# Routing slots relaid onto 128 partitions through DRAM, in an attention, mixture-of-experts and feed-forward kernel

### What is the reference?

```python
# attention: q, k, v are (8 batches, 8 heads, 576, 64); keys and values pooled by 8 to 72
k_p = k.reshape(B, H, Sp, pool, D).mean(axis=3)
v_p = v.reshape(B, H, Sp, pool, D).mean(axis=3)
attn = softmax(scale * np.matmul(q, k_p.transpose(0, 1, 3, 2)))
attn_out = np.matmul(attn, v_p)
x = attn_out.transpose(0, 2, 1, 3).reshape(B * S, H * D)      # 4608 x 512
# mixture of 8 experts, each token to its best two
noisy_logits = x @ w_gate + np.log1p(np.exp(x @ w_noise)) * noise
top2 = np.argpartition(-noisy_logits, 2, axis=1)[:, :2]
top2_w = softmax(of the two logits)
for e in range(E):
    for k in range(2):
        mask = top2[:, k] == e
        out[mask] += top2_w[mask, k, None] * (np.maximum(x[mask] @ w1[e], 0.0) @ w2[e])
# feed-forward
h = x @ w_in
out = (h - np.tanh(h)) @ w_out
```

### Which lines change?

The places of a batch go to DRAM (`slot_flat`) and come back on 128 partitions by 9 (`slot_w`, two buffers), so that nine indirect DMAs of 128 rows replace twelve of 96; the row numbers are relaid once, for all batches. GpSimd's four accumulating loads of a batch all stand ahead of its scatters. VectorE's wait for the scatters of the batch before becomes a wait for the store of its slots. The batch loops of the engines are written out. In the last batch VectorE waits for `rows_a` at the fifth head and no more at the second. The first increment of `y_sent`, for which ScalarE waits ahead of an eviction, stands at the start of GpSimd's program. SyncE loads `rows_all` ahead of the next expert's weights.

```diff
--- before.py
+++ after.py
@@ -73,6 +73,9 @@
 
     PAD = NB // 2
     x_rows = nc.dram_tensor("x_rows", (PAD + N, DM), f32).ap()
+    WAY = 2 * S // 128
+    slot_flat = nc.dram_tensor("slot_flat", (B, 2 * S), i32).ap()
+    row_flat = nc.dram_tensor("row_flat", (B, 2 * S), i32).ap()
     slot_row = nc.dram_tensor("slot_row", (E * CAP, 1), i32).ap()
     y_rows = nc.dram_tensor("y_rows", (2 * PAD + 2 * N, DM), f32).ap()
     tok_w = [nc.dram_tensor(f"tok_w{i}", (N,), f32).ap() for i in range(2)]
@@ -129,7 +132,8 @@
         slot_n, slot_r, slot_c, slot_i = (sb(n, [TP, 2, TT], i32, c=a_ctx) for n in ("slot_n", "slot_r", "slot_c", "slot_i"))
         wt = [sb(f"wt{i}", [TP, TT], c=a_ctx) for i in range(2)]
         row_all = sb("row_all", [TP, B, 2 * TT], i32, c=a_ctx)
-        row_id = sb("row_id", [TP, 2 * TT], i32, c=a_ctx)
+        row_w = sb("row_w", [128, B, WAY], i32, c=a_ctx)
+        slot_w = [sb(f"slot_w{i}", [128, WAY], i32, c=a_ctx) for i in range(2)]
         tri_f = sb("tri_f", [TP, TP], c=a_ctx)
         tri = sb("tri", [TP, TP], bf16, c=a_ctx)
         ones = sb("ones", [TP, TP], bf16, c=a_ctx)
@@ -196,7 +200,8 @@
 
 
         consts, dve_consts, loads0 = sem("consts"), sem("dve_consts"), sem("loads0")
-        zeroed = sem("zeroed")
+        zeroed, row_flat_out, row_w_in = sem("zeroed"), sem("row_flat_out"), sem("row_w_in")
+        slot_out, slot_in = sem("slot_out"), [sem(f"slot_in{i}") for i in range(2)]
         q_in = [sem(f"q_in{i}") for i in range(PAIRS)]
         k_in = [sem(f"k_in{i}") for i in range(2)]
         v_in = [sem(f"v_in{i}") for i in range(2)]
@@ -240,13 +245,6 @@
 
             eng.sem_inc(settled, 1)
 
-        def batches(eng, body):
-
-            body(0)
-            with eng.Fori(1, B - 1) as b:
-                body(b)
-            body(B - 1)
-
         POOL_CONSTS, DVE_CONSTS = 9, 9
 
         def is_first(b):
@@ -299,6 +297,10 @@
         def quarter(h, f):
 
             return h[:, 4 * f:4 * f + 4, 0:128]
+
+        def landed(b, i):
+
+            return 16 * (((b + 1) * WAY + 1 - i) // 2)
 
         block = ctx.enter_context(nc.Block())
 
@@ -354,8 +356,19 @@
                     sp.dma_start(x_v[:, bass.ds(b, 1), :, u * D:(u + 1) * D].rearrange("p o t d -> p (o t) d"),
                                  x_sb[:, :, u, 0:D]).then_inc(x_out[p], 16)
 
+            def store_slots(b):
+                sp.wait_ge(routed, b + 1)
+                sp.dma_start(slot_flat[b:b + 1, :].rearrange("o (p k) -> p (o k)", k=2 * TT),
+                             slot_i[:, :, :].rearrange("p i t -> p (i t)")).then_inc(slot_out, 16)
+
+            def load_slots(b):
+                sp.wait_ge(slot_out, 16 * (b + 1))
+                if b >= 2:
+                    for i in range(2):
+                        sp.wait_ge(scattered[i], landed(b - 2, i))
+                sp.dma_start(slot_w[b % 2][:, :], slot_flat[b:b + 1, :].rearrange("o (p n) -> p (o n)", n=WAY)).then_inc(slot_in[b % 2], 16)
+
             def store_route(b):
-                sp.wait_ge(routed, b + 1)
                 for i in range(2):
                     sp.dma_start(tw_v[i][:, bass.ds(b, 1), :], wt[i][:, :].rearrange("p (o t) -> p o t", o=1)
                                  ).then_inc(route_out, 16)
@@ -370,9 +383,12 @@
                     load_v(b + 1, 1)
                     load_q(b + 1, 1)
                 if not (isinstance(b, int) and b < 2):
+                    store_slots(b - 2)
                     store_route(b - 2)
                 if not is_first(b):
                     store_x(b - 1, 3)
+                if not (isinstance(b, int) and b < 2):
+                    load_slots(b - 2)
                 if not is_last(b):
                     load_q(b + 1, 2)
                 if ahead:
@@ -385,25 +401,29 @@
 
             body(0, ahead=True)
             body(1, ahead=True)
-            with sp.Fori(2, B - 2) as b:
+            for b in range(2, B - 2):
                 body(b, ahead=True)
             body(B - 2)
             for c in range(2, NCH):
                 sp.wait_ge(split_lo, 4 * (c - 1))
                 load_w(c, w_src(0, c))
             body(B - 1)
+            store_slots(B - 2)
             store_x(B - 1, 2)
+            load_slots(B - 2)
             store_x(B - 1, 3)
             store_route(B - 2)
+            store_slots(B - 1)
+            load_slots(B - 1)
             store_route(B - 1)
 
+            sp.wait_ge(counted, 1)
+            for i in range(2):
+                sp.wait_ge(scattered[i], landed(B - 1, i))
+            sp.dma_start(rows_all[:, 0:COLS], slot_row.rearrange("(p n) o -> p (n o)", n=COLS)).then_inc(rows_in, 16)
             for c in range(2):
                 sp.wait_ge(split_lo, 4 * (c + 3))
                 load_w(c, w_src(1, c))
-            sp.wait_ge(counted, 1)
-            for i in range(2):
-                sp.wait_ge(scattered[i], 16 * TT * B)
-            sp.dma_start(rows_all[:, 0:COLS], slot_row.rearrange("(p n) o -> p (n o)", n=COLS)).then_inc(rows_in, 16)
             sp.wait_ge(route_out, 32 * B)
             for i in range(2):
                 sp.dma_start(c_w[i][:, :], tok_w[i].rearrange("(p t) -> p t", t=TC)).then_inc(c_w_in, 16)
@@ -479,6 +499,7 @@
             pool.affine_select(out=tri_f[:, :], in_=tri_f[:, :], compare_op=ALU.is_gt, fill=0.0,
                                base=0, pattern=[[1, TP]], channel_multiplier=-1).then_inc(consts, 1)
             add_keys(0, 0)
+            pool.sem_inc(y_sent, 1)
             pool.iota(dump_i[:, :, :], pattern=[[0, COLS // SUB], [128, SUB]], base=0, channel_multiplier=1).then_inc(consts, 1)
             pool.iota(iota_i[:, :, :], pattern=[[0, TT], [1, E]], base=0, channel_multiplier=0).then_inc(consts, 1)
             pool.iota(base_i[:, :], pattern=[[CAP, E]], base=0, channel_multiplier=0).then_inc(consts, 1)
@@ -489,44 +510,39 @@
             pool.dma_start(slot_row.rearrange("(p n) o -> p (n o)", n=COLS), dump_i[:, :, :].rearrange("p b m -> p (b m)")).then_inc(zeroed, 16)
             pool.dma_start(x_rows[0:PAD, :], zero_x[:, :]).then_inc(zeroed, 16)
 
-            def scatter(b, choices=(0, 1)):
-
-                if 0 in choices:
-                    pool.wait_ge(routed, b + 1)
-                settle(pool)
-                for i in choices:
-                    for t in range(TT):
-                        n = i * TT + t
-                        if n >= 2:
-                            pool.wait_ge(scattered[n % 2], b * 16 * TT + 16 * (n // 2))
-                            settle(pool)
-                        pool.indirect_dma_start(slot_row, bass.IndirectOffsetOnAxis(ap=slot_i[:, i, t:t + 1], axis=0),
-                                                row_id[:, i * TT + t:i * TT + t + 1], None).then_inc(scattered[n % 2], 16)
+            def scatter(b):
+
+                pool.wait_ge(slot_in[b % 2], 16 * (b // 2 + 1))
+                for n in range(WAY):
+                    k = b * WAY + n
+                    wait(pool, scattered[k % 2], 16 * (k // 2))
+                    pool.indirect_dma_start(slot_row, bass.IndirectOffsetOnAxis(ap=slot_w[b % 2][:, n:n + 1], axis=0),
+                                            row_w[:, b, n:n + 1], None).then_inc(scattered[k % 2], 16)
 
             add_values(0, 0)
+            pool.dma_start(row_flat.rearrange("b (p k) -> p b k", k=2 * TT), row_all[:, :, :]).then_inc(row_flat_out, 16)
             add_keys(0, 1)
             add_values(0, 1)
+            pool.wait_ge(row_flat_out, 16)
+            pool.dma_start(row_w[:, :, :], row_flat.rearrange("b (p n) -> p b n", n=WAY)).then_inc(row_w_in, 16)
             pool.wait_ge(zeroed, 32)
+            pool.wait_ge(row_w_in, 16)
 
             def body(b, back=True):
                 if not is_last(b):
-                    add_keys(b + 1, 0)
-                    add_values(b + 1, 0)
+                    for part in range(2):
+                        add_keys(b + 1, part)
+                        add_values(b + 1, part)
                 if back:
-                    scatter(b - 2, (0,))
-                if not is_last(b):
-                    add_keys(b + 1, 1)
-                    add_values(b + 1, 1)
-                if back:
-                    scatter(b - 2, (1,))
+                    scatter(b - 2)
 
             body(0, back=False)
             body(1, back=False)
-            with pool.Fori(2, B - 1) as b:
+            for b in range(2, B - 1):
                 body(b)
 
             for i in range(2):
-                pool.wait_ge(scattered[i], 16 * TT * (B - 3))
+                pool.wait_ge(scattered[i], landed(B - 4, i))
             pool.dma_start(rows_a[:, :], slot_row.rearrange("(p n) o -> p (n o)", n=COLS)[:, 0:AHEAD * SUB]).then_inc(rows_a_in, 16)
             pool.wait_ge(toks_a_ready, 1)
             for p in range(PAIRS):
@@ -550,11 +566,10 @@
 
             scatter(B - 2)
             scatter(B - 1)
-            pool.sem_inc(y_sent, 1)
             send(0, rows_a, 0)
 
```

(14 more changed lines are left out.)

### Where does the old version spend its time?

One profiled execution on the slowest core, in us unless ns is written; L12 is line 12 of the kernel. 1 busy time (PEld: TensorE's weight loads), 2 busy tenths in 40 slices (PEclk: granted clock), 3 DMA queues, 4 the chain that ended last, 5 costly groups with the idle time before them and its releaser, 6 DMA issues.

```text
span 1999.1 us, 36280 instructions
## 1 busy us (share of the span) xinstructions
PE 1904.6 (95%) x13072; PEld 1732.7 (87%) x13073; DVE 999.7 (50%) x1928; ACT 820.0 (41%) x1720; POOL 532.8 (27%) x532
## 2 busy tenths in 40 slices
PE   5988778999999999999999969999999999999999
PEld 5887777898999999999998958999899999999998
DVE  3878652231313132131313137777766677777765
ACT  4877632332323132232324135444444444444444
POOL 2255443221221112211122122222222232223222
PEclk9999878999999999999999979999999999999999
DMA  8778612341313122131314130000000110000000
GB/s 206 169 163 166 148 30 94 125 141 42 136 52 126 42 83 95 50 129 42 126 49 140 42 126 32 32 31 31 31 31 31 52 43 31 31 31 31 31 31 22
DMA packets 107722, 152.42 MB, mean 76 GB/s; under 512 B 50624, under 2 KB 75328, under 8 KB 104864
## 3 DMA queue, kind: packets, MB, share of 16 engines
q1 hardware_dynamic: 81600, 98.98, 16.0%
q0 software_dynamic: 26080, 52.90, 9.9%
HBM read 111.52 MB, written 40.33 MB: 76 GB/s over the span
## 4 chain that ended last, share of the span: by engine, by line
PE 82%; DMA 6%; issue 5%; DVE 3%; POOL 2%; ACT 2%; POOLq 0%; another core or an unknown queue 0%; DVEq 0%; ACTq 0%; SPq 0%
PE banks L775 13%; PE banks L774 13%; PE banks L773 13%; PE banks L764 13%; PE banks L766 13%; PE banks L765 13%; DMA slot_row<-row_id,slot_i 5%; PE banks L754 3%; POOL slot_row L503 1%; DMA k_raw<-in_k 1%; PE banks L641 0%; ACT pr L920 0%; DVE w_lo L1306 0%; PE banks L800 0%; PE banks L802 0%
## 5 line engine op out<-in xcount | busy, mean ns | idle before, releaser
L764 PE MATMUL banks<-x_hi,w_hi 128*128 128x256 f32 x2304 | 640.1, 278 | 7.2 <-DVE x_lo L1325 6.3
L766 PE MATMUL banks<-x_hi,w_lo 128*128 128x256 f32 x2304 | 639.4, 278 | 0.0
L765 PE MATMUL banks<-x_lo,w_hi 128*128 128x256 f32 x2304 | 639.4, 278 | 0.0
L773 PE MATMUL banks<-w_hi,h_hi 128*128 128x512 f32 x1184 | 468.2, 395 | 9.0 <-issue 5.5
L775 PE MATMUL banks<-w_hi,h_lo 128*128 128x512 f32 x1184 | 466.7, 394 | 0.0
L774 PE MATMUL banks<-w_lo,h_hi 128*128 128x512 f32 x1184 | 463.7, 392 | 0.0
L764 PEld LDWEIGHTS banks<-x_hi,w_hi 128*128 128x128 f32 x2304 | 436.0, 189 | 10.3 <-DVE x_lo L1325 7.3
L765 PEld LDWEIGHTS banks<-x_lo,w_hi 128*128 128x128 f32 x2304 | 435.9, 189 | 2.4
L766 PEld LDWEIGHTS banks<-x_hi,w_lo 128*128 128x128 f32 x2304 | 435.8, 189 | 0.0
L604 POOL TENSOR_SCALAR large<-u_sq 128x512 uint8<-128x512 f32 x144 | 222.4, 1545 | 585.3 <-ACT u_sq L1079 317.8
L1332 DVE SCALAR_TENSOR_TENSOR h_lo<-banks,h_hi 128x512 fp32r<-128x512 f32 x144 | 99.3, 691 | 373.2 <-ACT h_hi L1008 197.8
(11 more groups left out here) (156 smaller groups left out, 2093.9 us busy)
## 6 DMA issues: line engine op xcount, KB each, us to landing
w_raw<-in_moe_w SPq DMA_DIRECT2D x32, 1024.0 KB
y<-y_rows SPq DMA_DIRECT2D x18, 1024.0 KB, 5.0
q_sb<-in_q SPq DMA_DIRECT2D x32, 288.0 KB
x_rows<-x_sb SPq DMA_DIRECT2D x64, 144.0 KB
out_x<-y_sb SPq DMA_DIRECT2D x36, 256.0 KB, 2.1
k_raw<-in_k SPq DMA_DIRECT2D x16, 288.0 KB
v_raw<-in_v SPq DMA_DIRECT2D x16, 288.0 KB
k_raw<-in_k POOLq DMA_DIRECT2D x16, 288.0 KB
```

The costliest lines, as they stand in the source:

```text
L764: pe.matmul(part, hi, x_hi[:, c, :], start=(c == 0), stop=False)
L765: pe.matmul(part, hi, x_lo[:, c, :], start=False, stop=False)
L766: mm = pe.matmul(part, lo, x_hi[:, c, :], start=False, stop=(c == NC - 1))
L773: pe.matmul(p_y[m][:, :], hi, w_hi[par][:, o:o + DM], start=(j == 0), stop=False)
```

### How fast was the old version?

| | before |
|---|---|
| time, median of 3 | 1995.78 us (1995.45 to 1996.97) |
| profiled execution | 2000.64 us, its span 1999.1 us |
| TensorE busy | 1904.6 us (95%) |
| VectorE busy | 999.7 us (50%) |
| ScalarE busy | 820.0 us (41%) |
| GpSimd busy | 532.8 us (27%) |
| mean granted TensorE clock | 0.982 of full speed |

### Did it help?

Faster: a run takes 1.3% less time than it did.

The changed kernel takes 1969.8 us (median of four runs, 1967.69 to 1973.75) against 1995.98 us before; the ratio is 0.9866, 95% interval 0.9846 to 0.9885. It is 26 us faster.

A forecast was written before the change was run, and what follows sets the result against it. The prediction took the kernel as not bound by one engine, with VectorE's standing still reaching the end. Terms of 7, 8 and 3 us, the rest 0, gave 18 us: 1978 us, range 1965 to 1990 us.

The forecast's parts named there:

- The last batch's wait for the first rows: VectorE's one 9.0 us wait, moved from second to fifth head, nine scatters over by then; counted nearly whole, 8 us.
- 3 us of clock: From 230 to 270 us the granted clock was 0.74; a stretch without the hole should give back some 3 us.
- VectorE's five waits for scatters: 17.8 us before VectorE copies row ids; becomes a wait for a small store long landed; 7 us counted.
- The tail: From the last batch's slot reduction to transposes behind the gather, 38.1 us: three scatters fewer save 4, trip costs 4; 0.
- The early permission to evict: In the tail ScalarE's 18.3 us wait goes, but the next gathered block still needs the last batch's slots.
- The straight-line bodies: Written-out batch loops save the loops' branches and cost code loads; counted 0.
- The strongest way to the other side: SyncE's queue waits twice more per batch, late loads: 36 us lost less the 18, 2014 us; slower had chance 0.08.

### Why was the prediction right, and where it was not?

**The main cause.** The kernel got faster because nine scatters of 128 rows took the place of twelve of 96 on GpSimd's in-order program, and VectorE was freed from waiting for them; on top of that VectorE's wait for the first rows could be moved to a later head. No part alone gives the 26 us: with twelve scatters and no trip through DRAM, all else as after, the kernel took 1990.37 us instead of 1969.8 us; with VectorE's wait for the scatters put back alone it took 1989.95 us (beside 1997.76 us for the kernel before); with the rows wait put back alone it took 1982.0 us. By the ratios to the kernel before these are 22, 18 and 14 us, 54 us for a gain of 26 (20.6 and 12.2 us for the first and the last by the medians): they do not add up. Two of the prices hold more than their name. VectorE's wait put back also exposed the trip through DRAM, for which GpSimd then waited 40.8 us from 100 to 250 us instead of 9.1 us. And of the rows wait's price the traces show only 7.5 us where the wait stands. The changed order of GpSimd's accumulating loads was in all these kernels and was not tried alone.

**The size: 18 us forecast, 26 us measured, inside the range.** Point by point:

- *The last batch's wait for the first rows, 9.0 us of VectorE time, counted as 8 us plus 3 us of clock: right in mechanism, and only together with the rest.* From the last batch's second key transposes to the first early block the time fell from 41.8 to 28.5 us, 13.3 us. The granted clock from 230 to 270 us rose from 0.74 to 0.87. But the forecast added this to the other terms as if it stood by itself; of what it rests on it named only that nine scatters should be over by the fifth head: with the same move and the early permission to evict made in the old kernel, the time was 1999.64 us beside 1994.34 us. VectorE then stood 15.77 us for the sixth batch's scatters. They were over only nearly: a wait of 4.5 us stayed.
- *VectorE's five waits for scatters, 17.8 us, counted as 7 us because TensorE had only an eighth to gain: about right in size for the loop, but it left out what came in place of the waits.* From batch 2 to the last batch the time fell from 183.3 to 177.9 us in these two traces; two other traces with the same new loop have 181.6 and 177.6 us. VectorE's new waits for accumulated keys and values, 16.9 us against none, come near to the 17.8 us that it was spared. These loads stand behind the scatters, which wait for slots from DRAM, and TensorE stood 4.81 us at 125 us and 7.64 us at 183 us.
- *The tail, counted as 0 (three scatters fewer against the trip through DRAM, 4 us each): this is the step that failed.* The time from the first early block's transposes to the third block's fell from 60.1 to 51.0 us, 9.0 us. In it, the stretch from the last slot reduction to the transposes behind the gather fell from 38.1 to 31.9 us. The trip took 3.0 us (1.36 and 1.64 us in the chain). The last batch's scatters took 21.3 us before, from the first one's start to the end of the last (297.09 to 318.37 us), and 11.1 us after (274.66 to 285.80 us). With twelve scatters in the changed program they took 15.4 us (290.32 to 305.71 us), so about 4 of these 10.1 us go with the number; the other 6 us are spacing. Against them stand 2.5 us more from the slot reduction to the first scatter (4.4 us against 1.9 us) and 1.5 us more behind the last one (16.4 us against 15.0 us), which leaves the 6.2 us. The earlier place of SyncE's load of all rows does not show: SyncE issued it 1.3 us after the end of the last scatter's instruction in both kernels (at 319.65 and 287.04 us). Another 2.8 us fell ahead of the last slot reduction, in the first early block, where the granted clock was 0.92 (251 to 273 us) instead of 0.79 (273 to 297 us before).
- *The early permission to evict, counted as nothing: right.* With it given late again the kernel took 1968.31 us. ScalarE stood 9.22 us for it and TensorE had no hole there.
- *The straight-line bodies, counted as 0: right.* With those of TensorE, ScalarE and VectorE closed into loops again it took 1971.74 us, ratio 0.9878 against 0.9866.
- *The strongest way to the other side, SyncE's two extra waits a batch, 6 us lost in each of six batches: a loss of this size did not come about,* though part of its mechanism is there. The slot store took 6.43, 7.47 and 9.37 us to land in the loop, and from 60 to 340 us GpSimd stood 19.9 us for first halves of values that SyncE loads, against 0.7 us before. The trip mostly runs beside GpSimd's scatters, and GpSimd's waits for slots come in every other batch, not each: four of them, 17.5 us.

The spacing of the last scatters can be read off GpSimd's timeline. Before, the third of twelve waited 5.16 us for the first to land, and later ones 0.7 us at every other place:

```profile
298.30 0.92 POOL L503 DMA_INDIRECT slot_row<-row_id,slot_i  x1 [0.30 <-issue]
304.37 0.91 POOL L503 DMA_INDIRECT slot_row<-row_id,slot_i  x1 [5.16 <-DMA slot_row<-row_id,slot_i]
305.58 0.91 POOL L503 DMA_INDIRECT slot_row<-row_id,slot_i  x1 [0.30 <-issue]
307.24 0.91 POOL L503 DMA_INDIRECT slot_row<-row_id,slot_i  x1 [0.75 <-DMA slot_row<-row_id,slot_i]
```

After, nine follow one another every 1.27 us and none waits:

```profile
274.66 0.97 POOL L519 DMA_INDIRECT slot_row<-row_w,slot_w  x1 [2.88 <-DMA slot_w<-slot_flat]
275.93 0.97 POOL L519 DMA_INDIRECT slot_row<-row_w,slot_w  x1 [0.30 <-issue]
277.20 0.97 POOL L519 DMA_INDIRECT slot_row<-row_w,slot_w  x1 [0.30 <-issue]
```

Why the scatters landed faster there was not isolated; what differs is also what else was on the DMA engines, and the semaphore increments that the old program made between its scatters. With twelve scatters and without those increments, the last twelve also went out mostly every 1.2 us, so the gain in spacing is not due to the 128 partitions alone.

One more reading of the profile: the accumulating loads cannot leave GpSimd's queue. The Trainium skill, "DMA: Bandwidth & Descriptors", section "SWDGE vs HWDGE vs iDMA", states that a transfer that accumulates per element must be issued from GpSimd. In all traces here they are, and their place behind the scatters is what couples the scatters to the pooling: in the kernel with twelve scatters and no trip TensorE stood 7.16, 4.72, 3.83 and 5.28 us in four successive batches.

### What carries over to other kernels?

When one in-order queue serves two consumers (here scatters, and loads that the next batch needs), its length can be a limit even while the engine is 27% busy; count instructions per round, not only bytes. Before moving a wait, look for the next wait on the same resource: a move that was worth some 12 us once the consumer was decoupled was worth nothing before. When a wait goes, ask what the engine will stand for next: here VectorE's waits for scatters became waits for loads behind the scatters. And terms that lie on one loop of waits must not be added up; ask for each what becomes the limit if it alone is done.

### What did the runs show of the hardware?

- An indirect DMA cost GpSimd nearly the same for 128 rows as for 96: 967 ns against 912 ns (medians of 72 and 96). Median landing was 2.7 us for both. So 1152 rows cost 8.7 us of issue as nine and 10.9 us as twelve (products of these medians). The Trainium skill, "DMA: Bandwidth & Descriptors", section "Anatomy of one DMA — SWDGE (gpsimd) path", fits the time of a DMA issued from GpSimd as about 2.0 us plus its bytes over a bandwidth; the shortest landings here, 1.9 and 2.0 us, agree, and the median is 0.7 us above.
- The landing time of a tiny transfer was longer where more was moving. The store of 4.6 KB of slots (96 x 12 x 4 bytes) and the load back, from the chain of the kernel after:

```profile
199.55 9.37 DMA slot_flat<-slot_i
208.94 4.01 DMA slot_w<-slot_flat
...
271.38 1.36 DMA slot_flat<-slot_i
272.76 1.64 DMA slot_w<-slot_flat
```

  The DMA share was 0.82 from 195 to 230 us and 0.17 from 251 to 273 us: 13.4 us for the trip in one, 3.0 us in the other. What else differs between the two places was not taken apart.
